# Last two passes of the second matrix ordered by row group, with fewer idle products and SyncE's wait for the rows

### What is the reference?

```python
def _moe2_ref(x, w_gate, w_output_gate, w1, w2):      # x 2304 x 512, 8 experts, w1 512 x 1024, w2 1024 x 512
    logits = x @ w_gate
    e_idx = np.argmax(logits, axis=1)
    logits_s = logits - logits.max(-1, keepdims=True)
    probs = np.exp(logits_s)
    probs /= probs.sum(-1, keepdims=True) + 1e-09
    gate_w = probs[np.arange(N), e_idx]
    eom = 1.0 / (1.0 + np.exp(-(x @ w_output_gate)))
    out = np.zeros((N, D), dtype=np.float32)
    for e in range(E):
        mask = e_idx == e
        h = np.maximum(x[mask] @ w1[e], 0.0)
        ye = h @ w2[e]
        out[mask] = gate_w[mask, None] * eom[mask, e, None] * ye
    return out
```

### What does the change do?

In the last two passes of a block, `down2` is cut into row groups: group 0 of pass 7 now comes ahead of the second half of the token transposes and of group 2 of pass 6. ScalarE takes each row group out where its products end, between the copies of the next tokens and the weight copies. The idle products go from (2, 2, 6) to (1, 1, 4) calls. The last wait for the scattered rows stands on SyncE and no longer on GpSimd. In the first block VectorE makes the reciprocal of the gates ahead of `tails_x`.

```diff
--- before.py
+++ after.py
@@ -54,7 +54,7 @@
 MCOLS = 2 * CHUNK + TAIL
 QK = 3
 ROUND = 1.5 * 2 ** 23
-WARM = (2, 2, 6)
+WARM = (1, 1, 4)
 EARLY = 3
 
 
@@ -382,6 +382,7 @@
             for p in range(2):
                 hold(sp, s_w2u[p], nb * (F2 // 2 * 16) + 16)
                 hold(sp, s_w2d[p], nb * (F2 // 2 * 16) + 16)
+            hold(sp, s_out, nb * (16 * GROUPS))
 
 
         @block.gpsimd
@@ -544,7 +545,6 @@
                 load_record(row)
                 gather(j)
             scatter(nb)
-            hold(pool, s_out, nb * (16 * GROUPS))
 
 
         @block.vector
@@ -791,9 +791,9 @@
                                            op1=ALU.subtract).then_inc(s_h2L, 1)
                     gates = rec_cur[:, :, 1].bitcast(F32)
                     if isinstance(j, int) and f == F2 - 1:
-                        tails_x(j, 1)
                         dve.wait_ge(s_rec0, 16)
                         V.reciprocal(gates, gates).then_inc(s_cur, 1)
+                        tails_x(j, 1)
                     elif f == F2 - 1:
                         tails_x(j, 1)
                     elif f == 3 and not isinstance(j, int):
@@ -980,10 +980,10 @@
             S.activation(col[:, 3, :], col[:, 2, :], ACT.Exp, scale=-1.0).then_inc(s_exp, 1)
 
 
-            def heads_x(j, n, bank=5, ring=2):
+            def heads_x(j, n, bank=5, ring=2, ks=range(KD)):
 
                 par = (j + n) % 2
-                for k in range(KD):
+                for k in ks:
                     act.wait_ge(s_xtr, j * KD + (n * KD + k + 1))
                     src = banks[:, bank + k % ring, 0:SLOTS].rearrange("p (o n) -> p o n", o=1)
                     S.activation(xgH[:, bass.ds(par * KD + k, 1), :], src, ACT.Copy).then_inc(s_xgH, 1)
@@ -998,8 +998,17 @@
             def heads_down(j, n):
                 p = n % 2
                 act.wait_ge(s_w2d[p], j * (F2 // 2 * 16) + (n // 2 + 1) * 16)
-                wait(act, s_down2, j * (F2 * GROUPS) + (n - 1) * GROUPS)
+                slot_free = (F2 - 2) * GROUPS + 4 if n == F2 else (n - 1) * GROUPS
+                wait(act, s_down2, j * (F2 * GROUPS) + slot_free)
                 S.activation(wH[:, p, DM:W2COLS], wraw[:, p, DM:W2COLS], ACT.Copy).then_inc(s_2Hd, 1)
+
+            LAST_DOWN = {0: 3, 1: 5, 2: 6}
+
+            def scaled(j, g):
+
+                wait(act, s_down2, j * (F2 * GROUPS) + (F2 - 2) * GROUPS + LAST_DOWN[g])
+                S.activation(yo[:, g, :], banks[0:GROUP, g, :], ACT.Copy,
+                             scale=rec_cur[:, g, 1:2].bitcast(F32)).then_inc(s_yo, 1)
 
             heads_up(0, 0)
             heads_up(0, 1)
@@ -1012,15 +1021,17 @@
                     p = f % 2
                     wait(act, s_up, j * F2 + (f + 1))
                     S.activation(h2H[:, p, :], banks[:, 3 + p, 0:SLOTS], ACT.Relu).then_inc(s_h2H, 1)
-                    if f == F2 - 1:
-                        heads_x(j, 1)
-                    heads_up(j, f + 2)
-                    heads_down(j, f + 1)
+                    if f < F2 - 1:
+                        heads_up(j, f + 2)
+                        heads_down(j, f + 1)
+                heads_x(j, 1, ks=(0, 1))
                 act.wait_ge(s_cur, j + 1)
-                for g in range(GROUPS):
-                    wait(act, s_down2, j * (F2 * GROUPS) + (F2 - 1) * GROUPS + (g + 1))
-                    S.activation(yo[:, g, :], banks[0:GROUP, g, :], ACT.Copy,
-                                 scale=rec_cur[:, g, 1:2].bitcast(F32)).then_inc(s_yo, 1)
+                scaled(j, 0)
+                heads_x(j, 1, ks=(2, 3))
+                heads_up(j, F2 + 1)
+                scaled(j, 1)
+                scaled(j, 2)
+                heads_down(j, F2)
 
 
         @block.tensor
@@ -1284,33 +1295,45 @@
                     i = split3(o, wH[:, p, w], wL[:, p, w], xgH[:, row, :], xgL[:, row, :], k == 0, k == KD - 1)
                 i.then_inc(s_up, 1)
 
-            def down2(j, f):
-                p = f % 2
+            def down2_wait(j, f):
                 pe.wait_ge(s_2Ld, j * F2 + (f + 1))
                 pe.wait_ge(s_h2L, j * F2 + (f + 1))
                 if f == 0:
                     pe.wait_ge(s_yo, j * GROUPS + GROUPS)
+
+            def down2_group(f, g):
+                p = f % 2
                 w = slice(DM, W2COLS)
+                t = slice(g * GROUP, (g + 1) * GROUP)
+                o = banks[0:GROUP, g, :]
+                mm(o, h2H[:, p, t], wH[:, p, w], start=f == 0, stop=False)
+                mm(o, h2H[:, p, t], wL[:, p, w], start=False, stop=False)
+                mm(o, h2L[:, p, t], wH[:, p, w], start=False, stop=f == F2 - 1).then_inc(s_down2, 1)
+
+            def down2(j, f):
+                down2_wait(j, f)
                 for g in range(GROUPS):
-                    t = slice(g * GROUP, (g + 1) * GROUP)
-                    o = banks[0:GROUP, g, :]
-                    mm(o, h2H[:, p, t], wH[:, p, w], start=f == 0, stop=False)
-                    mm(o, h2H[:, p, t], wL[:, p, w], start=False, stop=False)
-                    i = mm(o, h2L[:, p, t], wH[:, p, w], start=False, stop=f == F2 - 1)
-                    i.then_inc(s_down2, 1)
+                    down2_group(f, g)
 
             tokens_first()
             pe.wait_ge(s_plan, 1)
             nb = pe.value_load(nblocks[0:1, 0:1], min_val=1, max_val=MAXB)
             with pe.Fori(0, nb) as j:
                 up2(j, 0)
-                for f in range(1, F2):
+                for f in range(1, F2 - 1):
                     up2(j, f)
-                    if f == F2 - 1:
-                        tokens_t(j, 1, (0, 1))
                     down2(j, f - 1)
+                up2(j, F2 - 1)
+                tokens_t(j, 1, (0, 1))
+                down2_wait(j, F2 - 2)
+                down2_group(F2 - 2, 0)
+                down2_group(F2 - 2, 1)
+                down2_wait(j, F2 - 1)
+                down2_group(F2 - 1, 0)
                 tokens_t(j, 1, (2, 3))
-                down2(j, F2 - 1)
+                down2_group(F2 - 2, 2)
+                down2_group(F2 - 1, 1)
+                down2_group(F2 - 1, 2)
 
 
 def constants():
```

### Where does the old version spend its time?

One profiled execution on the slowest core, in us unless ns is written; L12 is line 12 of the kernel. 1 busy time (PEld: TensorE's weight loads), 2 busy tenths in 40 slices (PEclk: granted clock), 3 DMA queues, 4 the chain that ended last, 5 costly groups with the idle time before them and its releaser, 6 DMA issues.

```text
span 867.1 us, 14621 instructions
## 1 busy us (share of the span) xinstructions
PE 827.2 (95%) x5277; PEld 742.3 (86%) x5277; DVE 331.4 (38%) x602; ACT 332.7 (38%) x624; POOL 285.3 (33%) x239
## 2 busy tenths in 40 slices
PE   6998999999999999999999999977999999999993
PEld 5887899999999999999999998746888888888883
DVE  2477234342222222232222222352555455455452
ACT  3565334233242223233222223612545545545542
POOL 2569244644232322333232221074121221221221
PEclk9999999999999999999999999988999999999998
DMA  8983211221122122412212230323554564465461
GB/s 301 301 302 106 73 62 48 73 73 47 63 73 73 36 73 73 135 47 73 73 38 72 73 117 1 126 69 68 159 191 154 156 191 157 151 195 158 153 195 60
DMA packets 43160, 99.45 MB, mean 115 GB/s; under 512 B 6913, under 2 KB 8067, under 8 KB 43110
## 3 DMA queue, kind: packets, MB, share of 16 engines
q1 hardware_dynamic: 37750, 87.39, 30.9%
q0 software_dynamic: 4944, 10.96, 4.3%
q10 hardware_dynamic: 432, 0.63, 0.2%
HBM read 89.50 MB, written 10.40 MB: 115 GB/s over the span
## 4 chain that ended last, share of the span: by engine, by line
PE 90%; issue 3%; POOL 2%; DVE 2%; ACT 1%; DMA 1%; SPq 0%; POOLq 0%; ACTq 0%; DVEq 0%
PE banks L1124 16%; PE banks L1125 16%; PE banks L1126 16%; PE banks L1156 6%; PE banks L1154 6%; PE banks L1155 6%; PE banks L1297 5%; PE banks L1298 5%; PE banks L1299 5%; PE banks L1051 1%; PE banks L1089 1%; PE banks L1075 1%; PE banks L1271 1%; PE banks L1194 1%; POOL ssum L414 1%
## 5 line engine op out<-in xcount | busy, mean ns | idle before, releaser
L427 POOL TENSOR_TENSOR wL<-wraw,wH 128x1024 fp32r<-128x1024 f32 x72 | 137.6, 1912 | 294.0 <-ACT wH L890 178.8
L1124 PE MATMUL banks<-xnH,wH 128*128 128x384 f32 x576 | 194.4, 337 | 1.4 <-DVE hid L644 1.4
L1126 PE MATMUL banks<-xnH,wL 128*128 128x384 f32 x576 | 194.2, 337 | 0.0
L1125 PE MATMUL banks<-xnL,wH 128*128 128x384 f32 x576 | 194.0, 337 | 0.0
L642 DVE TENSOR_TENSOR hv<-sig,banks 128x384 f32<-128x384 f32 x72 | 39.9, 554 | 281.4 <-PE banks L1126 281.4
L879 ACT ACTIVATE hidH<-hid 128x384 fp32r<-128x384 f32 x72 | 37.9, 527 | 205.6 <-DVE hid L644 205.6
L1124 PEld LDWEIGHTS banks<-xnH,wH 128*128 128x128 f32 x576 | 108.1, 188 | 4.9 <-issue 1.7
L1125 PEld LDWEIGHTS banks<-xnL,wH 128*128 128x128 f32 x576 | 108.1, 188 | 3.2
L1126 PEld LDWEIGHTS banks<-xnH,wL 128*128 128x128 f32 x576 | 108.0, 188 | 0.0
L1156 PE MATMUL banks<-wH,hidL 128*128 128x512 f32 x216 | 85.6, 396 | 0.0
L1154 PE MATMUL banks<-wH,hidH 128*128 128x512 f32 x216 | 85.0, 394 | 0.5 <-DVE hidL L646 0.5
(11 more groups left out here) (154 smaller groups left out, 1245.2 us busy)
## 6 DMA issues: line engine op xcount, KB each, us to landing
wraw<-w_moe SPq DMA_DIRECT2D x132, 256.0 KB
wraw<-w_moe SPq DMA_DIRECT2D x36, 768.0 KB, 4.4
vr<-v_rows SPq DMA_DIRECT2D x15, 320.0 KB, 4.8
qt<-q_t SPq DMA_DIRECT2D x16, 288.0 KB, 5.3
y_rows<-y_sb SPq DMA_DIRECT2D x6, 768.0 KB, 6.6
kt<-k_t SPq DMA_DIRECT2D x15, 288.0 KB, 4.2
kr<-k_rows SPq DMA_DIRECT2D x16, 256.0 KB, 3.3
mask<-c_mask SPq DMA_DIRECT2D x4, 160.0 KB, 5.8
```

The lines of the kernel that those rows point to most:

```text
L427: nc.gpsimd.tensor_tensor(wL[:, p, c0:c1], wraw[:, p, c0:c1], wH[:, p, c0:c1].bitcast(F32), ALU.subtract).then_inc(s_l, 1)
L1124: mm(out_ap, wh, xh, start=first, stop=False)
L1125: mm(out_ap, wh, xl, start=False, stop=False)
L1126: return mm(out_ap, wl, xh, start=False, stop=last)
```

### What were the times without the change?

| | |
|---|---|
| time, median of 3 (lowest to highest) | 866.41 us (865.43 to 868.35) |
| the profiled execution, its own time | 868.8 us |
| its span in the profile | 867.1 us |
| mean granted clock of TensorE | 0.985 |
| PE busy | 827.2 us (95%) |
| ACT busy | 332.7 us (38%) |
| DVE busy | 331.4 us (38%) |
| POOL busy | 285.3 us (33%) |
| chain that ended last | PE 90%, issue 3%, POOL 2%, DVE 2%, ACT 1%, DMA 1% |

### Faster or slower?

Run time went down by 0.79%.

The changed kernel took 860.22 us (median of 4, 859.1 to 860.98) beside 867.13 us of the kernel before in the same comparison (median of 4, 865.43 to 868.35). The ratio is 0.9921 with a 95% interval of 0.9900 to 0.9943: 4.9 to 8.7 us less, 6.9 us in the middle.

The account below looks back on a forecast made before the run. TensorE was taken to set the time in the second mixture's loop. From 866.4 us, 1.2 us for the routing, 1.3 us for the last block's scatters and 0.5 us for the close gave 863.4 us, range 861.3 to 865.6.

Parts of the forecast that it names:

- the end of the program: Last block and close: last scatter 1.3 us earlier, and 0.5 us less between its end and the span's end.
- The last wait: After the last scatter: with SyncE waiting for the rows, some of the 8.7 us of landing and closing overlaps, 0.5 us.
- The scatters: Last block: group 0 taken out some 2 us earlier, its scatter away before the last group is ready, 1.3 us less.
- The idle products: Routing before the loop: one idle product fewer starts VectorE's scan about 1.6 us earlier; 1.2 us counted after GpSimd's gates.
- The first block: Second mixture's loop: TensorE sets the time, its one long idle stretch being the 5.7 us gap behind ScalarE.
- the 5.7 us gap: First block of the loop: TensorE idle behind ScalarE, whose first operation starts at 592.40 after 9.54 us idle.
- a lower clock in the first products: Start of the loop: with fewer idle products, a lower clock would be hidden behind ScalarE's late entry.
- The block borders: Seven borders between blocks: same products and slack in ScalarE's later weight copies, so nothing gained and nothing lost.

### Why was the prediction wrong in size, and what the change does?

The direction was forecast and the size was not: 3.0 us was forecast, 6.9 us (4.9 to 8.7 us) was measured. Of the 3.9 us between them, 1.6 us is one term, the move of the last wait from GpSimd to SyncE; another 0.2 to 1.1 us may be the idle products; 1.1 to 2.7 us stay unexplained.

**The main cause: the end of the program is 3.5 us shorter, and it was forecast as 1.8 us.** Two mechanisms make it up, and both hold in every profile that has them.

- *The last wait, forecast 0.5 us, measured 2.1 us: the term that was mis-sized.* The prediction saw 8.7 us between the last scatter and the end of the span and counted half a microsecond of overlap, from no row. With the wait moved to SyncE alone, that stretch fell to 6.66 us and the kernel took 862.03 us beside 866.05 us (ratio 0.9968, 0.9947 to 0.9988: 1.0 to 4.6 us less). Bytes per slice of the end show where the time lay. The kernel before, 854 to 867.1 us in 40 slices of 0.33 us, GB/s; then the changed kernel, 848 to 858 us in slices of 0.25 us:

```profile
GB/s 0 0 0 0 0 0 0 163 250 131 6 225 231 88 6 250 225 69 6 0 0 0 0 0 0 0 0 0 0 0 0 0 0 0 0 0 0 0 0 0
```

```profile
GB/s 213 262 180 57 8 0 0 0 230 279 172 33 8 213 279 189 33 8 0 0 0 0 0 0 0 0 0 0 0 0 0 0 0 0 0 0 0 0 0 0
```

  The last bytes move in slice 19 of the first (up to about 860.2) and in slice 18 of the second (up to about 852.5), in both less than 2 us after GpSimd's last scatter ends (858.36 and 850.71). What shrank is what comes after the last byte: 6.9 us before, 4.9 us after. What fills it is GpSimd's DRAIN at the close of the program (line 73 of the kernel), a record that the profile does not count as busy. The kernel before, then the changed kernel (line, engine's sequencer, operation, count: ns shortest/median/longest, first and last start us):

```profile
L73 POOLq DRAIN  x1: 6447/6447/6447, 860.5 to 860.5; - x1
```

```profile
L73 POOLq DRAIN  x1: 8182/8182/8182, 849.0 to 849.0; - x1
```

  In the kernel before, GpSimd's wait for the rows is released at 860.38 us, its DRAIN starts at 860.46 and ends at 866.91. In the changed kernel the DRAIN's record opens at 848.99, ahead of the last scatter's, and ends at 857.17, although SyncE's wait is released only at 852.73. From the end of the last scatter to the end of the DRAIN it is 8.54 us in all five profiles with the wait on GpSimd, and 6.45 or 6.46 us in the three with the wait on SyncE. So GpSimd needs 6.45 us to close in either kernel. Before, it stood 2.1 us for the rows and closed after that; now the rows land while it closes, and all of those 2.1 us are hidden. What GpSimd does inside the DRAIN the trace does not show. The Trainium skill, page "Perfetto Trace Analysis", section "DMA Instruction — SWDGE (GPSIMD)", says that the record of such a scatter ends when the last descriptor is written and not when the data has moved; the trace agrees, with bytes still moving more than 1.5 us past the record's end.

- *The scatters, forecast 1.3 us, measured 1.43 us: right.* From the last product's end to the last scatter's end it is 3.15 us in the three profiles with the new order and 4.57 or 4.58 us in the five with the old one. Group 0 is out and under way before the last product ends, so two scatters are left in place of three.

**The idle products: forecast 1.2 us; timed as 0.3 to 4.2 us, so their size stays open.** The mechanism was right: the counting product stood behind the idle ones, and with one product less VectorE's scan, which needs the count, starts 2.64 us after the reduction of the last logits, in the two first traces 1.37 us earlier (1.6 us was forecast). But the prediction took the 4.01 us of its one trace as the state before. That number depends on the clock: 2.64 us with both products at full clock (four passes in 1.98 us), 3.93 to 4.63 us with part of them at the lower level (3.41 to 3.78 us). And it took the first gather and the entry to the loop as the path. The loop's first product does come earlier, 19.4 to 19.6 us after the last logits in the three profiles with fewer idle products against 20.6 to 21.5 us in the five others, but TensorE then stands 3.3 to 5.4 us for the second gather all the same. The path to TensorE leads through GpSimd's further chain, 18 scatters of records, the load of the next records and the second gather. It takes 42.4 to 46.1 us from the slot numbers, a spread of 3.7 us between executions that is larger than the shift of the scan, and TensorE waits at its end in every profile without the gap. With the idle products reduced alone the kernel took 864.26 us beside 866.05 us (ratio 0.9974, 0.9952 to 0.9996), so there is a gain; how large, the interval leaves between 0.3 and 4.2 us.

**The first block: the step of the prediction that failed outright.** It called the 5.7 us gap behind ScalarE the one long idle stretch of TensorE in the loop. Profiled a second time, the same kernel had no such gap and a wait of 4.8 us for the second gather instead, and six kernels with one or more parts of the change had that wait too (2.8 to 5.4 us). The gap was one execution's, and it hid the wait that is there in the others: the transposes of the second tokens began 58.65 us after the last logits, against 51.9 to 55.4 us in the seven other profiles, and found the tokens landed. So in those seven the loop's first block is bounded by GpSimd and its transfers. The change did not make the new wait, and nothing shows that it removes the gap. Whether some of the four timed executions of the kernel before had the gap, their times do not tell. No term of the forecast's sum rested on the gap, so this error did not move the number.

**The clock: a lower clock in the first products was forecast to be hidden, and the lower clock that counts lies elsewhere.** During or right behind the wait for the second gather the granted clock fell from 1.00 to 0.50, from 2.4 to 1.2 GHz, in the changed kernel, in the second profile of the kernel before and in four others; it held at 1.00 in the kernel with the new order and SyncE's wait but the old idle products. A lower clock ahead of that wait is indeed hidden, now by the wait. The stretch from there to the last product took 235.4 to 236.5 us in the six profiles in which the clock fell and 233.9 and 234.0 us in the two in which it did not: 1.5 to 2.6 us. The Trainium skill, page "TensorE: Matmul & The Clock Gate", section "Why this matters for your kernels", names idle gaps between bursts of products as what drops the clock; here the clock fell with a wait of 2.8 us in one profile and held through one of 3.0 us in another, so the length of the wait alone did not decide it.

**The block borders: forecast as nothing, and so it was.** The stretch of the blocks took 233.87 us in the old order and 233.97 us in the new one, each without a fall of the clock.

**The sum.** By the traces the end gives 3.5 us; timed alone, with the old idle products, it gave 2.8 us (1.1 to 4.4 us). For the idle products the scan's shift in the two first traces is 1.4 us, and the run of their own gave 2.3 us (0.3 to 4.2 us). That makes 4.2 to 5.8 us, which reaches into the 4.9 to 8.7 us of the whole but not to its middle. The rest, 1.1 to 2.7 us, is not attributed. No comparison held the changed kernel with and without the idle products side by side: with the old ones it took 859.59 us in one comparison, the whole change 860.22 us in another, so what the idle products add to the rest was not measured directly. The comparison of the whole had four executions of each kernel. In two larger ones, on two chips, the median of the kernel before was 866.05 us (31 executions) and 863.85 us (23 executions), both under the 867.13 us of the four; the 2.1 us ahead of any changed instruction in the first two traces are a difference of that kind. The stated range was too narrow for this: a stretch of 8.7 us was in sight, unexplained, and had been given half a microsecond with hardly any room around it.

### What carries over to other kernels?

In this kernel GpSimd took 6.45 us to close after its last work, so the wait for the last output was better put on SyncE, whose own DRAIN took 7 ns; the move was worth 2.1 us, more than the 1.4 us of the reordering of two passes. A long stretch at the end of the span in which no engine and no transfer is busy deserves as much room in a forecast as a stretch of work, and the records that are not counted as busy, listed by their line, can say whose it is. And before a gap is made the base of a sum, see whether it appears in a second execution: the longest idle stretch of TensorE in the first profile was in none of the seven others.

### What did the runs show of the hardware?

After the last byte of the last scatter the span ran on for 6.9 us with GpSimd holding the final wait and for 4.9 us with SyncE holding it. GpSimd's closing DRAIN took 6.45 us from its start in the five profiles in which it came behind GpSimd's own wait for the rows, and ended 6.45 or 6.46 us after the end of the last scatter in the three in which SyncE held the wait.

The same four idle passes took 1.98, 3.41, 3.50, 3.78 and 3.78 us in five executions at the same place of the program. In the first the granted clock was 1.00 all through; in the others it was 0.50 in most of the stretch.

GpSimd's chain from slot numbers to the second gather spread over 42.4 to 46.1 us in eight executions of nearly the same code, with the wait for the last scatter of records to land between 4.7 and 7.6 us of it.

In one profile of eight ScalarE stood 9.5 us at its entry to the loop and started at 592.40 us, though TensorE's products of the first two passes had ended by about 588.
